# A gate by silu, tanh, arctangent and sine in groups of four blocks, with the rest subtracted on VectorE

**Trace summary.** One profiled execution on the slowest core, in us unless ns is written; L12 is line 12 of the kernel. 1 busy time (PEld: TensorE's weight loads), 2 busy tenths in 40 slices (PEclk: granted clock), 3 DMA queues, 4 the chain that ended last, 5 costly groups with the idle time before them and its releaser, 6 DMA issues.

```text
span 1057.6 us, 14137 instructions
## 1 busy us (share of the span) xinstructions
PE 981.7 (93%) x4632; PEld 780.7 (74%) x4632; DVE 687.7 (65%) x1087; ACT 456.4 (43%) x786; POOL 455.8 (43%) x328
## 2 busy tenths in 40 slices
PE   7898899999999999999998867999999999999998
PEld 5676677777777777777776655788888888888886
DVE  7979999999799999998988999221221312113111
ACT  2254355545445554545556665433333333233323
POOL 6646545444444444444532556623233333333332
PEclk9999999999899999999999999999999999999999
DMA  7521011111111111111102121000000000000000
GB/s 291 194 76 46 1 67 43 70 45 45 45 45 45 45 45 45 45 45 46 46 1 90 45 70 36 1 1 30 0 0 30 0 30 0 0 30 0 30 1 30
DMA packets 9537, 46.22 MB, mean 44 GB/s; under 512 B 1184, under 2 KB 1312, under 8 KB 6432
## 3 DMA queue, kind: packets, MB, share of 16 engines
q1 hardware_dynamic: 9504, 45.82, 12.1%
HBM read 41.09 MB, written 4.72 MB: 43 GB/s over the span
## 4 chain that ended last, share of the span: by engine, by line
PE 56%; DVE 28%; issue 11%; ACT 2%; DMA 1%; POOL 1%; DVEq 0%; POOLq 0%; ACTq 0%; SPq 0%
PE acc L1036 16%; PE h L1022 8%; PE h L1024 8%; PE h L1023 8%; PE acc L1040 8%; DVE hidden L835 7%; DVE hidden L867 5%; DVE hidden L846 5%; DVE ring L760 3%; DVE hidden L858 2%; DVE at_sb L795 2%; PE a_ps L976 2%; PE a_ps L980 1%; PE y_ps L1004 1%; DVE hidden L839 1%
## 5 line engine op out<-in xcount | busy, mean ns | idle before, releaser
L418 POOL TENSOR_TENSOR g_sb<-hidden,g_sb 128x512 fp32r<-128x512 f32 x192 | 265.0, 1380 | 575.0 <-ACT g_sb L522 566.9
L1036 PE MATMUL acc<-g_sb,w_sb 128*128 128x512 f32 x1152 | 307.5, 401 | 30.1 <-ACT g_sb L522 25.6
L1036 PEld LDWEIGHTS acc<-g_sb,w_sb 128*128 128x128 f32 x1152 | 209.2, 189 | 82.0 <-ACT g_sb L522 31.9
L874 DVE SCALAR_TENSOR_TENSOR hidden<-h,hidden 128x512 f32<-128x512 f32 x96 | 66.5, 692 | 294.9 <-ACT hidden L572 290.2
L1022 PE MATMUL h<-x_sb,w_sb 128*128 (+1 forms) x576 | 234.3, 407 | 0.4 <-issue 0.2
L1024 PE MATMUL h<-x_sb,w_sb 128*128 (+1 forms) x576 | 227.1, 394 | 0.0
L1023 PE MATMUL h<-x_sb,w_sb 128*128 (+1 forms) x576 | 226.7, 394 | 0.0
L572 ACT ACTIVATE hidden<-h 128x512 f32<-128x512 f32 x96 | 57.4, 598 | 254.7 <-PE h L1024 254.7
L1040 PE MATMUL acc<-g_sb,w_sb 128*128 128x512 f32 x576 | 165.1, 394 | 0.2 <-POOL g_sb L418 0.2
L559 ACT ACTIVATE hidden<-hidden 128x512 f32<-128x512 f32 x96 | 60.6, 632 | 229.0 <-DVE hidden L839 229.0
L1040 PEld LDWEIGHTS acc<-g_sb,w_sb 128*128 128x128 f32 x576 | 108.3, 190 | 25.9 <-POOL g_sb L418 2.4
(11 more groups left out here) (116 smaller groups left out, 986.1 us busy)
## 6 DMA issues: line engine op xcount, KB each, us to landing
ring<-loads SPq DMA_DIRECT2D x22, 1152.0 KB, 5.1
x_sb<-weights SPq DMA_DIRECT2D x16, 384.0 KB, 6.1
ring<-weights SPq DMA_DIRECT2D x16, 384.0 KB, 3.1
out<-x_sb SPq DMA_DIRECT2D x5, 768.0 KB, 3.3
hidden<-loads SPq DMA_DIRECT2D x1, 1152.0 KB, 9.1
x_sb<-loads SPq DMA_DIRECT2D x1, 1152.0 KB, 11.1
out<-ring SPq DMA_DIRECT2D x3, 256.0 KB, 2.1
u_sb<-u_rows SPq DMA_DIRECT2D x1, 192.0 KB, 2.6
```

Of the source, the lines that this page charges most:

```text
L418: nc.gpsimd.tensor_tensor(g_sb[:, par, 1, :], q_sb[:, par, :], g_sb[:, par, 0, :].bitcast(F32), ALU.subtract).then_inc(g_rest, 1)
L1036: nc.tensor.matmul(acc[c][:, :], w_sb[:, part, f, DM + c * P:DM + (c + 1) * P], g_sb[:, i, 0, :], start=f == 0 and part == 0, stop=False)
```

**Starting point.**

| | us |
|---|---|
| median of 3 runs | 1057.92 |
| the profiled execution, its span | 1059.56, 1057.6 |
| TensorE busy | 981.7 (93%) |
| VectorE busy | 687.7 (65%) |
| ScalarE busy | 456.4 (43%) |
| GpSimd busy | 455.8 (43%) |
| VectorE's five gate operations (L867, L835, L839, L846, L858) | 106.9, 104.5, 100.5, 71.7, 66.4 |
| GpSimd's rest of `g` (L418), both networks | 265.0 |

**Reference program.**

```python
for t in range(S):
    cur = einsum('bhd,bhe->bhde', u[None] * kt, vt)
    y[:, :, t] = einsum('bhd,bhde->bhe', rt, state + cur)
    state = w[None, :, :, None] * state + einsum('bhd,bhe->bhde', kt, vt)
...
h = x @ w_in                                   # first network
sp = where(h > 20, h, log1p(exp(minimum(h, 20))))
x = (h * tanh(sp)) @ w_out
...
h = maximum(x @ w_in2, 0)                      # second network
out = (h * h) @ w_out2
```

**Change tried.** The gate becomes h·tanh(softplus(h)) = √½ · silu(h) · (sin(2·arctan((1 − tanh(h/2))/2) + π/4) + √½), with the factor √½ applied where `acc` is copied out. ScalarE does silu and tanh for four blocks, changes its function table, does four arctangents and four sines, changes the table back, and rounds four blocks. VectorE does one operation a block, and subtracts the rests of the four at the group's end (in the second network GpSimd still does). TensorE does four up steps, and then four down steps with one pair of heads each. `AHEAD` goes from 3 to 8 pairs of heads that run ahead of the first down step. VectorE, not ScalarE, rounds the second network's weights. `g_sb` has four slots.

```diff
-AHEAD = 3
+GROUP = 4
+GROUPS = FT // GROUP
+AHEAD = 2 * PAIRS
...
@block.scalar
+            def gate(j, f):
...
+                nc.scalar.activation(c_sb[:, i, :], h_ps[f % 2][:, :], ACT.Silu)
+                nc.scalar.activation(t_sb[:, i, :], h_ps[f % 2][:, :], ACT.Tanh, scale=0.5).then_inc(h_used, 1)
+            def arc(j, f):
...
+                nc.scalar.activation(t_sb[:, i, :], t_sb[:, i, :], ACT.Arctan, scale=-0.5,
+                                     bias=0.5).then_inc(angle, 1)
+            def sin(j, f):
...
+                nc.scalar.activation(t_sb[:, i, :], t_sb[:, i, :], ACT.Sin, scale=2.0,
+                                     bias=math.pi / 4).then_inc(sine, 1)
+            def mlp1_group(j, i, passed=None, late=None):
+                group = range(GROUP * i, GROUP * (i + 1))
+                for m, f in enumerate(group):
+                    gate(j, f)
+                    if passed and m == 1:
+                        round_x(*passed)
+                nc.scalar.preload_act_table_set("trig_and_small")
+                for f in group:
+                    arc(j, f)
+                if late:
+                    round_x(*late)
+                for f in group:
+                    sin(j, f)
+                nc.scalar.preload_act_table_set("silu_and_others")
+                for f in group:
+                    round_g(j, f)
...
@block.vector
+            def gated(j, f):
...
+                dve.wait_ge(sine, t + 1)
+                nc.vector.scalar_tensor_tensor(out=c_sb[:, i, :], in0=t_sb[:, i, :], scalar=ROOT_HALF,
+                                               in1=c_sb[:, i, :], op0=ALU.add, op1=ALU.mult).then_inc(act_done, 1)
+            def rest_g(j, f):
...
+                dve.wait_ge(g_round, t + 1)
+                nc.vector.tensor_tensor(g_sb[:, i, 1, :], c_sb[:, i, :], g_sb[:, i, 0, :].bitcast(F32),
+                                        ALU.subtract).then_inc(g_rest, 1)
...
             def mlp1_tile(j):
+                for i in range(GROUPS):
...
+                    for f in range(GROUP * group, GROUP * (group + 1)):
...
+                            gated(tile, f)
...
+                        take_y(*now)
+                    if not (last_tile(j) and tile is not j):
+                        for f in range(GROUP * group, GROUP * (group + 1)):
+                            rest_g(tile, f)
+                    if last_tile(j) and i:
+                        for m in range(GROUP):
+                            round_w2(GROUP * (i - 1) + m)
...
@block.tensor
             def mlp1_tile(j, last):
+                for i in range(GROUPS):
...
+                    for m in range(GROUP):
...
+                        up_step(MLP2 if tile is not j and last and m >= 2 else MLP1, tile, f)
+                        if passed and m == 1:
+                            transposes(*passed)
+                    for m in range(GROUP):
+                        if now:
+                            unit_first(now[0], PAIRS * now[1] + m)
+                        down_step(j, GROUP * i + m)
+                        if now:
+                            unit_last(now[0], PAIRS * now[1] + m)
```

More of the change, by code:

```diff
@@ L1 @@
+import math
 from contextlib import ExitStack
@@ L37 @@
 W1_EARLY = 9
-AHEAD = 3
+GROUP = 4
+GROUPS = FT // GROUP
+AHEAD = 2 * PAIRS
 MLP1, MLP2 = 1, 2
-H_CAP = 9.010913347279288
+ROOT_HALF = math.sqrt(0.5)
+SCRATCH = 2048
 W_MIN, W_MAX = 0.7, 1.0
@@ L163, in build @@
         up = sem("up")
-        e_done = sem("e_done")
-        h_low = sem("h_low")
         h_used = sem("h_used")
[L167 to L171, removed]
+        angle = sem("angle")
+        sine = sem("sine")
         relu = sem("relu")
@@ L221, in y_parts, with batch_after, batch_at @@
             return banks(j, b * PAIRS)[2][:, 0:DM].rearrange("p (g t) -> p g t", g=KT)
[L223 to L234, removed]
-            if last_tile(j):
[L237 to L241, removed]
+        def batch_after(j, b):
+            return (j, b + 1) if b < BATCH - 1 else (j + 1, 0)
+        def batch_at(j, i):
+            now = (j + 1, i + 2) if i < 2 else (j + 2, i - 2)
+            passed = (j + 1, i + 1) if i < 3 else (j + 2, 0)
+            if last_tile(j):
+                return None, None
+            if last_tile(j + 1) and i >= 2:
+                return None, passed if i == 2 else None
+            return now, passed
         def steps_of(j):
-            return [(s, j if s < FT - 2 else j + 1, (s + 2) % FT) for s in range(FT)]
+            return [(s, j if s < FT - GROUP else j + 1, (s + GROUP) % FT) for s in range(FT)]
         def is_start(n):
@@ L451, in batch_end, with mlp1_tile @@
                                         ALU.mult).then_inc(dv, 1)
[L453 to L468, removed]
+            def mlp1_tile(j):
+                for i in range(GROUPS):
+                    now, _ = batch_at(j, i)
+                    following = batch_after(*now) if now and not (last_tile(now[0]) and now[1] == BATCH - 1) else None
+                    if following:
+                        batch(*following)
+                    if is_start(j):
+                        for f in range(W1_EARLY + 4 * i, min(W1_EARLY + 4 * i + 4, FT)):
+                            split_weights(w1_stage, w1_in, f)
+                    if following:
+                        batch_end(*following)
+                    if last_tile(j) and i:
+                        for m in range(GROUP):
+                            split_weights(w2_stage, w2_in, FT + GROUP * (i - 1) + m)
             batch(0, 0)
@@ L481, in _, with split_weights @@
             batch_end(1, 0)
-            batch(1, 1)
-            rest_g(0, 1)
-            tile_steps(0)
+            for b in (1, 2):
+                batch(1, b)
+                batch_end(1, b)
+            mlp1_tile(0)
             with pool.Fori(1, TILES - 2) as j:
[L486 to L494, removed]
+                mlp1_tile(j)
+            mlp1_tile(TILES - 2)
+            mlp1_tile(TILES - 1)
+            pool.wait_ge(g_rest, FT * TILES)
+            for f in range(FT):
+                rest_g(TILES, f)
+                if f < GROUP:
+                    split_weights(w2_stage, w2_in, 2 * FT - GROUP + f)
+            with pool.Fori(TILES + 1, 2 * TILES) as j:
+                for f in range(FT):
+                    rest_g(j, f)
         @block.scalar
         def _(act):
-            def split_weights(stage, ins, n):
-                f = n % FT
+            def split_weights(stage, ins, f):
                 s = f % len(ins)
                 act.wait_ge(ins[s], 16 * (f // len(ins) + 1))
-                if n >= FT:
-                    act.wait_ge(down, FT * (TILES - 1) + f + 1)
                 nc.scalar.activation(w_sb[:, 0, f, :], stage[:, s * WCOLS:(s + 1) * WCOLS],
@@ L516, in round_g, with copy_out @@
                 t = FT * j + f
[L517 to L524, removed]
+                i = f % GROUP
+                act.wait_ge(act_done, t + 1)
+                if not (isinstance(t, int) and t < GROUP):
+                    act.wait_ge(down, t - GROUP + 1)
+                nc.scalar.activation(g_sb[:, i, 0, :], c_sb[:, i, :], ACT.Copy).then_inc(g_round, 1)
+            def copy_out(j, dst, c, scale=1.0):
                 if c == KT - 1:
@@ L545, in step @@
-            def step(kind, j, f, passed=None, slice2=None, begun=False, finished=None):
-                t = FT * j + f
[L547 to L575, removed]
@@ new lines, in gate @@
+                if not (isinstance(t, int) and t < GROUP):
+                    act.wait_ge(g_rest, t - GROUP + 1)
+                nc.scalar.activation(c_sb[:, i, :], h_ps[f % 2][:, :], ACT.Silu)
+                nc.scalar.activation(t_sb[:, i, :], h_ps[f % 2][:, :], ACT.Tanh, scale=0.5).then_inc(h_used, 1)
+            def arc(j, f):
+                i = f % GROUP
+                act.wait_ge(h_used, FT * j + f + 1)
+                nc.scalar.activation(t_sb[:, i, :], t_sb[:, i, :], ACT.Arctan, scale=-0.5,
+                                     bias=0.5).then_inc(angle, 1)
@@ L577, in copy_last, with relu_step @@
+            def relu_step(j, f, rounds=True):
+                t = FT * j + f
+                i = f % GROUP
+                act.wait_ge(up, t + 1)
+                act.wait_ge(act_done, t - GROUP + 1)
+                nc.scalar.activation(t_sb[:, i, :], h_ps[f % 2][:, :], ACT.Relu).then_inc(relu, 1)
+                if rounds:
+                    if f:
+                        round_g(j, f - 1)
+                    else:
+                        round_g(j - 1, FT - 1)
             def copy_last(dst):
@@ L603, in _ @@
             act.sem_inc(acc_free, KT)
-            step(MLP1, 0, 0)
-            step(MLP1, 0, 1)
-            exponential(0, 2)
+            mlp1_group(0, 0, late=(1, 0))
             def mlp1_tile(j):
-                dst = x2_sb[:, at(0 if last_tile(j) else j), :, :]
[L610 to L624, removed]
+                for i in range(GROUPS - 1):
```

(208 more changed lines are left out.)

93 lines of the change are left out of this document (20 added, 73 removed).

**Estimate beforehand.** TensorE was to set the pace: 30 us saved in blocks with recurrence, 10 to 15 in the last tile, nothing in the second network, about 6 lost at the start, near minus 36 us: 1,022 us, range 1,004 to 1,048.

**After the run.** New time over old: 0.9468, so faster.

The changed kernel takes 1003.0 us, the median of 4 runs (998.74 to 1005.58), beside 1058.62 us for the kernel before in the same runs. The ratio is 0.9468, with a 95% interval of 0.942 to 0.9516. The prediction of 1,022 us had the direction, and its range of 1,004 to 1,048 us begins 1 us above the measured time.

What follows compares the result with a forecast made beforehand.

Steps and rivals of the forecast that it cites:

- this mechanism: Gate: VectorE goes from five operations to two, about 4.5 us a block down to 1.4 to 2.6.
- the gain per block: First network with recurrence: a block falls from 6.19 us to 5.62 plus 0.15; 0.42 us over 72 blocks, 30 us.
- The last tile of the first network: The tile without recurrence, VectorE busy 27 of 28 us: 10 to 15 us saved.
- The fear that the chain through two table changes would barely be covered: Last tile of the first network: gate's chain barely covered, so the saving is counted at 10 to 15 us.
- The second network: Already TensorE's, busy 394 of 397 us: no gain.
- The first and the fifth tile: Start of the kernel: five more pairs run exposed before the first down step, costing about 6 us net.
- The rival: If chain through both table changes and four roundings outlasts down steps, TensorE stops 3.5 us per group: 1,105 us; slower 0.09.

Runs made afterwards that it cites:

- the old order with three operations: The kernel before, without the Newton step of the gate's reciprocal, so three VectorE gate operations a block and not five: 992.58 us.
- the other run: The changed kernel with eight more VectorE products a group in 19 of 24 groups, right before the four gated products: 1096.11 us.

**Why the direction was right and the size too small.**

**The main cause.** The gain comes from VectorE's gate operations. In the kernel before, five of them a block, with the recurrence's own, kept VectorE busy for 190 of 205 us in the second and third tile; TensorE waited for its state updates, sums and masks, and a block took 6.36 us. Taking two of the five away in the old kernel, with the order of blocks, GpSimd's rests and ScalarE's functions as they were, gave 992.6 us and 5.74 us a block, with no wait of TensorE's own in the second and third tile. The changed kernel, with two a block, reached 5.65 us a block and 1003.0 us. The prediction named this mechanism, and that TensorE would then set the pace; both hold. Of the 24 us that the second and third tile became shorter, 14.3 are TensorE's idle time; the other 9.7 are its busy time, at a mean granted clock of 0.98 before and 1.00 after.

**The order by groups is hardly a source of the gain.** The new order (four up steps, then four down steps) takes 90.35 us a tile, and 91.9 where GpSimd and not VectorE subtracts the rests; the old order with three operations takes 91.86. The groups allow the arctangent and the sine with two table changes per four blocks, and cost at the start: the first tile ends at 179.5 us and in the old order with three operations at 161.3. Nor is the order tolerant of load: eight more products a group, put before the gated ones, cost 93 us, with VectorE busy in 130 of 216 us, since the fourth pair's mask stands behind them and TensorE waits 3.12 us a group for it.

**The mis-sized term: the gain per block.** The prediction took 6.19 us a block from 21 blocks counted in a stretch of 130 us, and 5.77 us for TensorE alone, from one distance between two blocks plus an estimate for the transposes: 0.42 us a block. By the ends of tiles a block took 6.36 us before (305.2 us over 48) and 5.65 us after (271.1 over 48): 0.71 us. For the second to fourth tile that is 34.1 us and not 20.2, and this term alone makes 14 us of the miss. The larger part, 0.17 us, is the count. The stretch was cut at round times and not at tile ends, and one gate operation shows 21 times in it and another 20: such a count is good to one block in 20, or 0.3 us a block. The other 0.12 us are TensorE's own time. 5.77 us was right for the old order, which took 5.74 with three operations; in the new order TensorE's own work takes less. Four up steps behind one another, with the transposes, take 8.74 us (292.22 to 300.96, first two rows), where four single ones took 9.34, 2.25 us each (last two rows) and 2.59 with the transposes. The four down steps with their pairs take 13.86 us and took 13.53, so the group gains about 0.07 us a block. The prediction counted nothing for this.

```profile
292.22 0.48 PE L1041 MATMUL h<-x_sb,w_sb 128*128 x1
...
300.96 0.37 PE L995 MATMUL a_ps<-ring 48*128 48x128 f32 x1
...
202.02 0.48 PE L1010 MATMUL h<-x_sb,w_sb 128*128 x1
...
204.27 0.37 PE L964 MATMUL a_ps<-ring 48*128 48x128 f32 x1
```

**The last tile of the first network.** Counted at 10 to 15 us, measured 19.5. Before, TensorE waited 21.9 us there for the rounded part of `g`, the end of the gate's chain:

```profile
PE acc L1036 <- ACT g_sb L522: 21.9, 14, 1.8
```

VectorE and GpSimd had been in each other's way there: two of VectorE's gate operations took 1.84 and 1.88 us on average, beside GpSimd's rests and its splits of the second weights. Of the five now one is left, at 0.69 us, and the rests are 0.69 us each. The fear that the chain through two table changes would barely be covered in that tile did not come true: TensorE waits 0.6 us for ScalarE there, and 7.5 us for the second weights.

**The second network.** Counted as unchanged. Its first tile became 7.7 us longer: TensorE waits 4.3 us for GpSimd's first rest, which stands behind four splits of the second weights on GpSimd, and runs at half clock for some us behind that wait (its busy time there went from 65.3 to 68.4 us). The remainder became 4.6 us shorter, because two more up steps, about 2 us each, are done ahead. Both together are +3.1 us.

**The first and the fifth tile.** Five pairs of heads moved from the fifth tile to the start, before the first down step. The prediction had 24 blocks' gain less 6 us for this, about −4 us; measured are +3.1 and −13.1, so −10. The two up steps that run further ahead, about 4 us, lie in the +3.1.

**The rival.** The strongest case against the forecast was that the chain of gate, table changes, products, roundings and rests outlasts the down steps, so that TensorE stops once per group, 1,105 us. Nothing of this shows between 100 and 540 us of the changed kernel: in the group from 301 us on the last of the four rests ends at 319.2 us, and the first down step of that group begins at 324.2. The two table changes are 1.28 us each and lie in ScalarE's slack. But the chain has no room for much more: with eight products a group put into it the kernel takes 1096.1 us, and with GpSimd's rests and sixteen products spread over the group 1130.3.

Summed, the prediction had −20 (second to fourth tile), −4 (first and fifth), −12.5 (sixth) and 0 (second network), 36 us; the profiled runs show −34, −10, −19.5 and +3, 60.5 us; the medians differ by 55.6.

What stays open is which of the two counted in the last tile of the first network, VectorE's busy time or the length of the gate's chain: leaving out the Newton step in the old kernel shortens both, and took that tile from 93.1 to 76.3 us.

**What to carry to other kernels.**

Here two engines were both over 90% busy and waited for each other: TensorE 5.96 and VectorE 5.94 us of a block of 6.4. By the busy times alone, taking work from VectorE gains no more than the difference between 6.4 and 5.96; the two operations taken away gained 0.62 us a block, since the waits went too and the clock stayed full. Whether work taken from TensorE would do the same was not tried. Take the time of a block from marks that recur (the copy that ends each tile), not from counts in a stretch cut at round times. And before a long chain is put on an in-order engine, look what stands behind it there: the price is set by the instruction that waits in line, here the mask of the fourth pair, more than by the engine's busy time.

**What the hardware showed that was not expected.**

**TensorE's clock at the start.** The changed kernel's TensorE runs at half clock, 1.2 GHz, from 76 to 89 us, at the end of the eight pairs that run ahead. From 70 to 76 us, before the clock fell, it had done little more than one pair of scores and a set of transposes, with waits of 1.64 and 2.06 us for VectorE. Windows view, and an up step's matmul before and after the clock came back:

```profile
76.00:89.00 13.00, 12.54 (x49) 10.26 (x49) 6.07 (x18) 2.40 (x4) 4.32 (x4) 0.50 0.14 41
```

```profile
87.79 0.63 PE L1042 MATMUL h<-x_sb,w_sb 128*128 x1
...
90.65 0.39 PE L1042 MATMUL h<-x_sb,w_sb 128*128 x1
```

By an estimate from the clock alone, the work of those 13 us would take at most 6.5 us less at 2.4 GHz. In the old order with three operations the clock is 1.00 from 55 to 161 us. With the eight products before the gate, where TensorE stops 3.1 us in every group, the mean granted clock from 203 to 419 us is 0.93. Such a wait costs more than its length: a tile there takes 20.6 us longer than in the changed kernel (111 and 90.35 us), and its four waits are 12.5 us.

**A table change.** It takes 1.28 us, and the next activation starts 0.02 us behind it (ScalarE, changed kernel):

```profile
301.56 0.59 ACT L528 ACTIVATE hidden<-h 128x512 f32<-128x512 f32 x1
302.17 1.28 ACT L550 ACT_TABLE_LOAD   x1
303.47 1.67 ACT L534 ACTIVATE hidden<-hidden 128x512 f32<-128x512 f32 x3
```

From the end of the tanh at 302.15 us to the arctangent it is 1.32 us. The Trainium skill, "ScalarE: Activation LUTs", section "What ACT_TABLE_LOAD costs", gives 1,283 ns for the load and about 1,380 ns of drain besides; the trace agrees on the first and shows no such drain here.

**VectorE beside GpSimd.** The same eight VectorE products take 4.91 us with GpSimd idle and 7.63 us beside three GpSimd operations. GpSimd's are stretched too: the second took 1.63 us there and 1.32 us in the other run. VectorE's sums with one of two inputs from PSUM were not stretched: in the changed kernel the 128x384 sum of the rest of `x` takes 0.56 us at 298.28 us, with a GpSimd operation beside it through its whole length (297.89 to 298.91), and the sum that makes `y`, which no GpSimd operation overlaps, takes 0.56 us too. In the last tile of the first network before the change, two gate operations with both inputs in SBUF, beside GpSimd's rests and splits, took 1.84 and 1.88 us on average. The Trainium skill, "SBUF — State Buffer", section "SBUF: two separate sides", says that VectorE with two SBUF inputs and GpSimd share a port pair that one of them holds for a whole instruction; the numbers here agree with that.
